# The second head's last transposed block moves into the bank of the value products: three blocks in each bank

**Profile.** One profiled execution on the slowest core, in us unless ns is written; L12 is line 12 of the kernel. 1 busy time (PEld: TensorE's weight loads), 2 busy tenths in 40 slices (PEclk: granted clock), 3 DMA queues, 4 the chain that ended last, 5 costly groups with the idle time before them and its releaser, 6 DMA issues. The chain is left out here.

```text
span 845.9 us, 17430 instructions
## 1 busy us (share of the span) xinstructions
PE 824.1 (97%) x6864; PEld 770.3 (91%) x6864; DVE 449.8 (53%) x996; ACT 398.2 (47%) x1019; POOL 396.5 (47%) x290
## 2 busy tenths in 40 slices
PE   5999999999999989999999999999999999999998
PEld 4888888888888879999999999999999999989987
DVE  6999999999999855332231323413224123384231
ACT  5999999999999943221111211212111112244231
POOL 4998777677771100064090550914608247191000
PEclk9999999999999999999999999999999999999999
DMA  7544334433341012200000000000000102122221
GB/s 179 121 117 113 83 93 117 121 88 84 84 109 56 14 40 87 63 1 29 1 1 29 1 29 1 2 29 1 29 2 1 53 16 90 38 96 86 91 78 62
DMA packets 27759, 49.36 MB, mean 58 GB/s; under 512 B 5344, under 2 KB 14112, under 8 KB 27680
## 3 DMA queue, kind: packets, MB, share of 16 engines
q1 hardware_dynamic: 24944, 43.54, 18.4%
q10 hardware_dynamic: 2736, 4.72, 1.5%
HBM read 38.81 MB, written 8.85 MB: 56 GB/s over the span
## 5 line engine op out<-in xcount | busy, mean ns | idle before, releaser
L860 DVE SCALAR_TENSOR_TENSOR h_lo<-psum,h_hi 128x288 fp32r<-128x288 f32 x128 | 58.6, 458 | 244.9 <-ACT h_hi L785 244.9
L785 ACT ACTIVATE h_hi<-psum 128x288 fp32r<-128x288 f32 x128 | 52.7, 412 | 256.1 <-PE psum L721 256.1
L719 PE MATMUL psum<-u_split,w_hi 128*128 128x288 f32 x512 | 152.0, 297 | 3.1 <-PEq L135 3.1
L721 PE MATMUL psum<-u_split,w_lo 128*128 128x288 f32 x512 | 152.1, 297 | 0.0
L720 PE MATMUL psum<-u_split,w_hi 128*128 128x288 f32 x512 | 151.7, 296 | 0.0
L492 DVE TENSOR_REDUCE neg_max<-psum 128x1 f32<-128x576 f32 (+1 forms) x160 | 119.2, 745 | 24.1 <-PE psum L254 22.5
L501 DVE SCALAR_TENSOR_TENSOR probs<-psum,thresh,exp_scores 128x576 f32<-128x576 f32 (+1 forms) x160 | 129.5, 809 | 0.8 <-ACT exp_scores L367 0.8
L930 POOL TENSOR_TENSOR conv<-x_t,cw 128x576 f32<-128x576 f32 x14 | 16.1, 1152 | 232.3 <-DVE x_t L868 231.8
L367 ACT ACTIVATE exp_scores<-psum,neg_max 128x576 f32<-128x576 f32 (+1 forms) x160 | 117.9, 737 | 0.0
L253 PE MATMUL psum<-qk_split 128*128 128x288 f32 (+1 forms) x320 | 106.0, 345 | 10.5 <-DVE qk_split L480 9.5
L719 PEld LDWEIGHTS psum<-u_split,w_hi 128*128 128x128 f32 x512 | 97.0, 189 | 3.9 <-issue 3.3
(11 more groups left out here) (125 smaller groups left out, 1856.5 us busy)
## 6 DMA issues: line engine op xcount, KB each, us to landing
qk_raw<-in_qk SPq DMA_DIRECT2D x60, 288.0 KB, 4.4
out<-o_sb ACTq DMA_DIRECT2D x18, 256.0 KB, 2.0
w_stage<-in_w SPq DMA_DIRECT2D x16, 256.0 KB, 3.2
v_main<-in_v SPq DMA_DIRECT2D x16, 256.0 KB, 2.7
conv<-in_w SPq DMA_DIRECT2D x16, 256.0 KB, 2.7
conv_dram<-conv SPq DMA_DIRECT2D x7, 576.0 KB, 3.1
gates<-conv_dram SPq DMA_DIRECT2D x7, 576.0 KB, 3.7
probs<-in_qk SPq DMA_DIRECT2D x4, 288.0 KB, 4.9
```

The lines of the kernel that those rows point to most:

```text
L719: nc.tensor.matmul(out, w1_hi[:, cols], u_hi[:, half, d], start=(d == 0), stop=False)
L721: mm = nc.tensor.matmul(out, w1_lo[:, cols], u_hi[:, half, d], start=False, stop=(d == DB - 1))
```

**Timings so far.**

- timed runs, median (lowest to highest): 846.94 us (846.76 to 847.90)
- the profiled execution, its own time: 847.64 us
- its span in the trace: 845.9 us
- TensorE clock granted, mean over the span: 0.995
- attention, first to last row block: about 9 to 306 us of the span
- steps of all five blocks, steady state: 17.80 us for a pair, 3.56 us for a step

**Computes.**

```python
# 1. attention, 8 heads of 64, keeps only scores within tau of the row's maximum
scores = q @ k.T / sqrt(64)
scores = where(scores >= scores.max(-1) - tau, scores, -1e9)
attn = exp(scores - scores.max(-1)); attn /= attn.sum(-1) + 1e-9
x = attn @ v                                  # to (4, 576, 512)
# 2. mixing along the sequence, then a perceptron
u = x + (x.T @ U @ V).T
x = u + relu(u @ w_ch1) @ w_ch2               # 512 -> 2048 -> 512
# 3. causal convolution of 5 taps as a gate, a value product, an output product
gate = sigmoid(sum_k conv_w[k] * shifted(x, k))
out = (gate * (x @ w_val)) @ w_out
```

**Change tried.** The second head's main transposes are three instead of four, into bank 6. Its fourth block goes to bank 7, ahead of the tails and the reciprocals, which move up by 128 columns each; the bank's columns 0 to 127 stay with the value products. ACT's main copy of the second head takes three blocks, its copy out of bank 7 takes three in place of two. The first head is left as it was. `pt` keeps its layout, so that `weigh_values` and `normalise` read what they read before.

```diff
@@ transpose_main, transpose_tails
-                for kb in range(KM):
+                for kb in range(KM - a):
...
-                nc.tensor.transpose(psum[:, O_BANK, P:P + rows], probs[0:rows, m % 3, KM * P:KM * P + P],
+                nc.tensor.transpose(psum[:, O_BANK, P:P + rows], probs[0:rows, m % 3, 2 * S - P:2 * S],
                                     ident[0:rows, 0:rows])
-                mm = nc.tensor.transpose(psum[:, O_BANK, 2 * P:2 * P + rows], inv_cols[0:rows, m % 3],
+                nc.tensor.transpose(psum[:, O_BANK, 2 * P:2 * P + rows], probs[0:rows, m % 3, KM * P:KM * P + P],
+                                    ident[0:rows, 0:rows])
+                mm = nc.tensor.transpose(psum[:, O_BANK, 3 * P:3 * P + rows], inv_cols[0:rows, m % 3],
                                          ident[0:rows, 0:rows])
@@ evac_main, evac_tails
-                nc.scalar.copy(pt[:, m % 3, a * KM:(a + 1) * KM, 0:rows],
-                               psum[:, T_BANK].rearrange("p (a b) -> p a b", a=KM)[:, :, 0:rows]).then_inc(t_evac, 1)
+                nc.scalar.copy(pt[:, m % 3, a * KM:2 * KM - 1 if a else KM, 0:rows],
+                               psum[:, T_BANK].rearrange("p (a b) -> p a b", a=KM)[:, 0:KM - a, 0:rows]).then_inc(t_evac, 1)
...
-                nc.scalar.copy(pt[:, m % 3, 2 * KM:2 * KM + 2, 0:rows],
-                               psum[:, O_BANK].rearrange("p (a b) -> p a b", a=4)[:, 1:3, 0:rows]).then_inc(tail_evac, 1)
+                nc.scalar.copy(pt[:, m % 3, 2 * KM - 1:2 * KM + 2, 0:rows],
+                               psum[:, O_BANK].rearrange("p (a b) -> p a b", a=4)[:, 1:4, 0:rows]).then_inc(tail_evac, 1)
```

**Forecast.** PE was taken to be bound by its wait for bank 6 behind ACT's four-block copy; 0.22 + 0.22 + 0.11 + 0.13 + 0.03 = 0.71 us a pair, 11.2 us in all, took 846.94 to 835.7 us, range 832.8 to 840.5.

**Effect.** Faster: a run takes 1.3% less time than it did.

| | before | changed |
|---|---|---|
| median of the timed runs | 847.42 us (846.76 to 848.05, 4 runs) | 836.04 us (835.42 to 836.46, 4 runs) |
| ratio | | 0.9865, 95% interval 0.9854 to 0.9877 |
| profiled execution, span | 845.9 us | 833.6 us |
| five steps (a pair) in the steady state | 17.80 us | 17.09 us |
| waits, 60 to 250 us: ACT for transposes, DVE for scores | 15.7 and 15.1 us | 8.4 and 14.3 us |

The change saves 11.4 us, 1.35%. 835.7 us had been forecast, with a gain of 11.2 from a median of 846.94; a fourth execution has since raised that median to 847.42.

A forecast was written before the change was run, and what follows sets the result against it.

The forecast's parts named there:

- Who bounds the step: Second head's transposes: PE waits for bank 6 until ACT's four-block copy ends, losing 0.92 us a pair.
- The size for 128 and 96 rows: Wait for bank 6: gain 0.22 us in blocks 0 and 1, 0.13 in the 96-row step of block 3.
- No reserve: Block 0 step: copy ends 162.09, PE can start 162.27, exactly its unhindered time, so the 0.22 us wait just goes.
- Block 2: ACT comes late from the w_ch1 conversion, so only the shorter copy's 0.11 us is gained; bounds 0 and 0.22.
- Block 4: PE waits 0.10 us for DVE's read of bank 7; of 0.13 gained 0.03 stay, bounds −0.03 and 0.13.
- The longer copy costs nothing: ACT's copy out of bank 7 grows from 0.38 to 0.48 us, with 0.2 us of cover before the value products.
- The clock: Barriers of stages 2 and 3: a fall to 1.2 GHz may drop out or a third come, 834.3 or 837.1; 8%.
- The signs of being wrong: ACT's idle time before the second head's copy gone in more than block 2, or PE waiting before the value products.
- DVE's wait for scores: In the changed profile, DVE's listed wait for scores falls from 15.1 to about 8 us in 190.
- the loop through bank 7 closes: Rival: DVE reads bank 7 late, the loop takes 3.69 us, 10.9 us slower, 857.8 us; 4%.

The follow-up runs named there:

- e2: Changed kernel with the second head's four blocks all transposed into bank 6, the fourth once more into bank 7, short copies kept: 840.79 us.
- e8: The kernel before with only the conversion of w_ch1 moved from ACT to POOL: 847.17 us.
- e1: Changed kernel with ACT's main copy of the second head four blocks long again, the copy out of bank 7 waiting for its end: 846.54 us.
- e5: Changed kernel with the conversion of w_ch1 moved from ACT to POOL, ahead of the subtraction that needs it: 834.83 us.
- e3: Changed kernel with the change undone in block 3 of each pair only: 836.91 us.
- e10: e1 with the edits of e5 and e6 added: 842.68 us.
- e7: Changed kernel with the edits of e5 and e6 together: 832.18 us.
- e4: The changed kernel once more, unedited: 836.16 us.
- e6: Changed kernel with a pair's row blocks in the order 128, 128, 96, 128, 96, so the short steps are apart: 835.70 us.

**Why the prediction was right, point by point.**

**Who bounds the step.** Right: the four-block copy and the wait for its bank. e2 shows it directly, with more work on PE and less time, and e8 shows that ACT's load as such is not the bound.

**The size for 128 and 96 rows.** Right, with 0.22, 0.22 and 0.13 forecast and 0.21, 0.22 and 0.13 measured. "No reserve" was nearly right: the transposes stand at their unhindered 0.13 us, and the copy's end lies 0.17 us ahead of them in blocks 0 and 1, where PE needs 0.15. The prediction had asked for 0.18, since it counted the stretch of 0.03, which lengthens the four transposes, as a later start as well. With the earlier transposes alone (e1) 0.2 us lie between score matmul and transposes in these steps, so part of the wait is back; with the short copy alone (e2) the wait is gone, but the extra transpose takes 0.11.

**Block 2.** Right, 0.11, and for the reason given; e5 removes the rest of it.

**Block 4.** Right, 0.03 forecast, 0.04 measured. e3 shows that the cause lies in the step before.

**The longer copy costs nothing.** Right in the changed kernel. It had been given 0.2 us of cover; the row of block 0 leaves 0.33 − 0.15 = 0.18. The prediction did not look at block 2, where the same sum leaves 0.22 − 0.15 = 0.07. e10 shows the price where the cover is used up.

**The clock.** The rival that a fall may drop out took place in the profiled execution, and not in the next one of the same kernel. It belongs to the spread of both kernels and not to the change: the timed executions of the kernel before with the highest granted clock, 0.998, took 846.4 to 846.7 us, the others 846.7 to 848.4.

**The signs of being wrong.** Neither came. ACT's idle time before the second head's copy is gone in block 2 alone (medians 0.21, 0.30, 0, 0.25 and 0.11 us), and PE starts the products at least 0.22 us behind the end of the copy out of bank 7, where a wait would leave 0.15 (e1, e10).

**One point was wrong.** DVE's wait for scores was to fall from 15.1 to about 8 us in 190; it is 14.3. The step of the argument that failed is the one that took DVE's slack to be its listed idle time, 15.1 us in 190 or 1.41 us a pair. DVE had more slack than the list of waits shows. The kernel before, in the step of block 0:

```profile
162.76 0.74 ACT L367 ACTIVATE exp_scores<-psum,neg_max 128x576 f32<-128x576 f32 x1
...
162.80 0.73 DVE L492 TENSOR_REDUCE neg_max<-psum 96x1 f32<-96x576 f32 x1
...
163.53 0.82 DVE L501 SCALAR_TENSOR_TENSOR probs<-psum,thresh,exp_scores 128x576 f32<-128x576 f32 x1
...
164.28 0.08 DVE L501 DVE_READ_ACCUMULATOR probs<-psum,thresh,exp_scores 128x1 f32 x1
```

and the changed kernel at the same place:

```profile
140.45 0.73 DVE L494 TENSOR_REDUCE neg_max<-psum 96x1 f32<-96x576 f32 x1
141.11 0.82 DVE L503 SCALAR_TENSOR_TENSOR probs<-psum,thresh,exp_scores 128x576 f32<-128x576 f32 x1
141.85 0.08 DVE L503 DVE_READ_ACCUMULATOR probs<-psum,thresh,exp_scores 128x1 f32 x1
141.85 0.29 DVE L516 TENSOR_TENSOR x_t<-psum,probs_t 128x128 f32<-128x128 f32 x1
```

An instruction of DVE that waits for nothing starts 0.07 to 0.08 us before the end of the one ahead (141.11 against 141.18). Before, `weights` started at 163.53, exactly at the end of L492: it had waited for ACT's exponentials, which end at 163.50. The read at 164.37 had waited for the products, which end at 164.33 in the earlier trace rows, and came 0.09 behind its usual place. Neither is listed, as both waits only fill up the overlap. When the second head's exponentials and the products came earlier against DVE, these hidden waits went first. DVE was busy for 173.38 of 190 us before, with 53.5 steps, and for 175.55 now, with 55.6 steps: 3.24 and 3.16 us a step. That is some 0.4 us of the 0.71 a pair; the listed wait gave only about 0.12 a pair. It did not change the sum, because PE is the bound in either case.

Not tried: a variant in which the loop through bank 7 closes altogether. That rival, which would have made the kernel slower, did not come true here: the load goes out 0.05 us behind DVE's read in block 4 and at least 0.18 behind it in the other steps. No run makes DVE read late in most steps, so the point from which that costs time isn't measured.

**What to carry to other kernels.**

Where one bank is shared by two groups of transposes, the time between "transposed" and "copied out" can be the bound, as here, even though the list of waits names others. Then try to spread the groups over the banks so that the group that is waited for is the short one. Moving work from a full wait to a place with slack pays until the slack is gone: work that out step by step, since neighbouring steps differ and a gain in one can be a wait in the next. After such a change look again at edits that were worthless before; two of them were worth 4.0 us together here (e7 against e4).

**What the runs showed of the hardware.**

- From the end of ACT's copy to the start of PE's next transpose into that bank 0.15 us pass when PE waits for it (162.31 to 162.46), and the four transposes then take 0.63 in place of 0.60 us. From the recorded end of PE's last transpose to ACT's start it is 0.03 (161.69 to 161.72).
- Instructions of ACT that wait for nothing overlap by 0.10 to 0.13 us in these traces, and those of DVE by 0.07 to 0.08. A wait shorter than that appears in no list: `weights` at 163.53 had one of 0.08 and shows no idle time.
- The granted clock stayed at 2.4 GHz through all of the attention's steady state in every profile. At the two barriers, where PE is idle for 3.1 and 1.95 us, it fell to 1.2 GHz for 3.4 us at both (at 309.2 and 752.9 us in the kernel before), at one of them (the first in the changed kernel's profile, the second in e6's), or at the first for twice as long (from 298.3 us for 6.8 us in e3), for kernels that are the same there.
